# Bucket attention, soft mixture of experts and tanh layer: another order for weight loads and weight splits

## The edit

- Halves 19 to 31 take other slots: 19 waits for the first group of layer 1 (slot 3), 20 and 21 for the second, 22 to 25 for the third, 26 to 29 for the fourth, 30 and 31 for the first steps of layer 2.
- w_out is loaded where w_in was, during the last pair of heads, and w_in behind half 31, in four loads of 512 columns.
- w_out is split by ScalarE (`woh`) and VectorE (`wol`) between layer 1 and the first hidden tile; GpSimd has no part in it, nor in the series of J = 0, which VectorE computes.
- The first 512 columns of `wst` are made in four tiles of 128 columns with `sot` repeated over 128 columns (`first_columns`); the other three parts go through `pcs` in one float32 matmul each (`fold_parts`), within the first steps J.
- For J < 12 the hidden tiles have three PSUM banks, since the fourth holds the parts; `gh` and `gl` have 6 buffers for 8.

```diff
-NG = 8
+NG = 6
 AHEAD = 5
-WO_FIRST = 4
+RING3 = 12
...
-    win = sb("win", [P, KT, F2])
+    wo_raw = nc.alloc_sbuf_tensor_at("wo_raw", [P, FT, 512], F32, offset=region_a)
+    wol = sb("wol", [P, FT, 512], F32R)
...
-    sot = sb("sot", [P, KT, SLOTS])
+    sot = sb("sot", [P, KT, P])
...
     at[0] = region_r
     gh = sb("gh", [P, NG, CH], F32R)
+    gl_a = sb("gl_a", [P, 2, CH], F32R)
     woh = sb("woh", [P, FT, 512], F32R)
-    wol = sb("wol", [P, FT, 512], F32R)
-    wo_raw = nc.alloc_sbuf_tensor_at("wo_raw", [P, FT, 512], F32, offset=region_r + 2 * 4 * KT * 512 + 4 * FT * 512)
+    win = sb("win", [P, KT, F2])
     assert at[0] <= end <= 229368, (at[0], end)
 
     at[0] = region_x
-    wph = sb("wph", [P, 4, 512], F32R)
-    wpl = sb("wpl", [P, 4, 512], F32R)
+    pcs = sb("pcs", [P, 512])
+    at[0] = region_x + 4 * KT * 512
+    gl_b = sb("gl_b", [P, 4, CH], F32R)
     ost = sb("ost", [P, 4, 512])
     assert at[0] <= region_lg
-    at[0] = region_a
+    gl = [gl_a[:, n] for n in range(2)] + [gl_b[:, n] for n in range(4)]
     nb = 4
-    gl = sb("gl", [P, NG, CH], F32R)
     at[0] = second_parity
     wst = sb("wst", [P, F2], F32R)
...
+    second_turn = [RING, RING + 1, RING + 2, 3, 6, 7, 8, 9, 10, 11, 12, 13, 14, 15]
+
     def place_of(n):
 
         if n < RING:
             return n, 1
-        turn, m = divmod(n - RING, 9)
-        return (RING + m, turn + 1) if m < 3 else (OWN + m - 3, turn + 2)
+        if n < 30:
+            s = second_turn[n - RING]
+            return s, 1 if s >= RING else 2
+        return RING + n - 30, 2
...
+
+        def bank_of(J):
+
+
+            if J < RING3:
+                return J % 3, J - 3
+            return (J - RING3 + 3) % 4, J - 4 if J > RING3 else None
...
-                if n >= RING:
-                    if n < RING + 3:
-                        sp.wait_ge(si_done, 1)
-                    elif n < RING + 9:
-                        sp.wait_ge(l1_done, 3 if n < RING + 5 else 4)
-                    else:
-                        sp.wait_ge(l2_done, n - RING - 8)
+                if RING <= n < 19:
+                    sp.wait_ge(si_done, 1)
+                elif 19 <= n < 30:
+                    sp.wait_ge(l1_done, 1 if n < 20 else 2 if n < 22 else 3 if n < 26 else 4)
+                elif n >= 30:
+                    sp.wait_ge(l2_done, n - 29)
                 sp.dma_start(slot[s], src).then_inc(ring_loaded[s], 16)
...
-            sp.dma_start(win[:, :, :], w_in_r).then_inc(win_loaded, 16)
+            sp.dma_start(wo_raw[:, :, :], w_out_r).then_inc(wo_loaded, 16)
             sp.wait_ge(s_ready, UNITS * PAIRS)
             for n in range(OWN, OWN + 3):
                 load_half(n)
             sp.wait_ge(x_stored, OUT_ALL)
-            for n in range(OWN + 3, RING + 3):
+            for n in range(OWN + 3, 32):
                 load_half(n)
-            for n in range(RING + 3, 32):
-                load_half(n)
-            for g in range(4):
-                load_wo(g)
+            sp.wait_ge(l2_done, 8)
+            for n in range(4):
+                load_win(n)
...
-            def wo_high(j):
-                pool.wait_ge(wo_loaded[j // 4], 16)
-                pool.tensor_copy(woh[:, j], wo_raw[:, j]).then_inc(wo_hi, 1)
-
-            def wo_low(j):
-                pool.wait_ge(wo_hi, j + 1)
-                pool.tensor_tensor(wol[:, j], wo_raw[:, j], woh[:, j].bitcast(F32), ALU.subtract).then_inc(wo_lo, 1)
-
-            pool.wait_ge(hid_t, 2)
-            for j in range(WO_FIRST):
-                wo_high(j)
-                wo_low(j)
-            for J in range(STEPS):
+            for J in range(1, STEPS):
                 series(J)
-                if WO_FIRST <= J < FT:
-                    wo_low(J)
...
                 r = J % nb
                 act.wait_ge(h_ready, J + 1)
+                h = hb[bank_of(J)[0]]
+                if J > nb:
+                    act.wait_ge(uu_done, J - nb)
                 if J >= nb:
-                    act.wait_ge(uu_done, J - (nb - 1))
                     act.wait_ge(cp_done, J - (nb - 1))
-                act.activation(sq[:, r], hb[r], ACT.Square).then_inc(sq_done, 1)
-                act.activation(th[:, r], hb[r], ACT.Tanh)
+                act.activation(sq[:, r], h, ACT.Square).then_inc(sq_done, 1)
+                if J:
+                    act.activation(th[:, r], h, ACT.Tanh)
                 act.wait_ge(sq_done, J + 1)
                 act.activation(uu[:, r], sq[:, r], ACT.Copy, scale=C5, bias=C3).then_inc(qq_done, 1)
+                if J == 0:
+                    act.activation(th[:, r], h, ACT.Tanh)
                 act.activation(mk[:, r], sq[:, r], ACT.Relu, scale=1.0, bias=small[:, 255:256]).then_inc(mk_done, 1)
 
             def high(J):
                         act.wait_ge(mm_done, c * FT + FT)
                     act.activation(ost[:, s], ob[s], ACT.Copy).then_inc(out_a, 1)
 
+            def first_hi(i):
+                act.wait_ge(wp_done, i + 1)
+                act.activation(wst[:, i * P:(i + 1) * P], ob[i][:, 0:P], ACT.Copy).then_inc(wst_hi, 1)
+
             def split_hi(n):
-                act.wait_ge(wp_done, n + 1)
-                act.activation(wst[:, n * 512:(n + 1) * 512], ob[n], ACT.Copy).then_inc(wst_hi, 1)
+                act.wait_ge(wp_done, 4 + n)
+                act.activation(wst[:, n * 512:(n + 1) * 512], hb[3], ACT.Copy).then_inc(wst_hi, 1)
 
             def wo_high(j):
-                act.wait_ge(wo_loaded[j // 4], 16)
                 act.activation(woh[:, j], wo_raw[:, j], ACT.Copy).then_inc(wo_hi, 1)
 
-            def part_high(n):
-                act.wait_ge(part_done, n + 1)
-                act.activation(wph[:, n], part_bank[n], ACT.Copy).then_inc(part_hi, 1)
-
-            part_high(0)
-            part_high(1)
-            split_hi(0)
-            split_hi(1)
+            act.wait_ge(wo_loaded, 16)
+            for j in range(8, FT):
+                wo_high(j)
+            act.wait_ge(hid_t, 2)
+            for j in range(4):
+                wo_high(j)
+            act.wait_ge(l2_done, 4)
+            for j in range(4, 8):
+                wo_high(j)
+            first_hi(0)
+            first_hi(1)
             for J in range(STEPS):
                 c, j = divmod(J, FT)
                 if j == COPY_AT and c:
...
                     copy_out(c - 1)
                 elementwise(J)
                 if J == 0:
-                    part_high(2)
-                    part_high(3)
+                    first_hi(2)
+                    first_hi(3)
                 if J == 1:
-                    split_hi(2)
-                    split_hi(3)
+                    split_hi(1)
                 if lagged(J) is not None:
                     high(lagged(J))
-                if WO_FIRST <= J < FT:
-                    wo_high(J)
+                if J == 4:
+                    split_hi(2)
+                if J == 8:
+                    split_hi(3)
             for J in range(STEPS - LAG, STEPS):
                 high(J)
             act.wait_ge(out_stored, (CHUNKS - 1) * 64)
...
                                             cst[r0:r0 + 32, c].bitcast(F32), ALU.subtract)
                 ins.then_inc(cst_ready, 1)
 
+            def wo_low(j, n):
+                dve.wait_ge(wo_hi, n + 1)
+                dve.tensor_tensor(wol[:, j], wo_raw[:, j], woh[:, j].bitcast(F32), ALU.subtract).then_inc(wo_lo, 1)
+
+            for n in range(FT):
+                wo_low((n + 8) % FT, n)
+
             dve.wait_ge(l2_done, 16)
             dve.tensor_copy(so[:, :], b23[:, 512:1024]).then_inc(so_ready, 1)
             dve.wait_ge(sot_done, 1)
-            dve.tensor_copy(sot[:, :, :], b01[:, 0:KT * SLOTS].rearrange("p (k s) -> p k s", k=KT)).then_inc(sot_ready, 1)
+            dve.tensor_copy(sot[:, :, :], b01[:, 0:512].rearrange("p (k s) -> p k s", k=KT)).then_inc(sot_ready, 1)
 
...
             def low(J):
                 dve.wait_ge(gh_done, J + 1)
-                dve.tensor_tensor(gl[:, J % NG], gg[:, J % nb], gh[:, J % NG].bitcast(F32), ALU.subtract).then_inc(gl_done, 1)
+                dve.tensor_tensor(gl[J % NG], gg[:, J % nb], gh[:, J % NG].bitcast(F32), ALU.subtract).then_inc(gl_done, 1)
 
             def tanh_and_g(J):
 
                 r = J % nb
-                dve.wait_ge(uu_done, J + 1)
-                dve.scalar_tensor_tensor(gg[:, r], uu[:, r], 1.0, hb[r], ALU.add, ALU.mult).then_inc(tt_done, 1)
-                if lagged(J) is not None:
+                h = hb[bank_of(J)[0]]
+                if J == 0:
+                    dve.wait_ge(qq_done, 1)
+                    dve.tensor_tensor(uu[:, r], uu[:, r], sq[:, r], ALU.mult).then_inc(first_series, 1)
+                    dve.wait_ge(first_series, 1)
+                else:
+                    dve.wait_ge(uu_done, J)
+                dve.scalar_tensor_tensor(gg[:, r], uu[:, r], 1.0, h, ALU.add, ALU.mult).then_inc(tt_done, 1)
+                if J > 1 and lagged(J) is not None:
```

(144 more changed lines are left out.)

## The computation

```python
def _attn_ref(q, k, v, proj):        # q, k, v: (2, 8, 768, 64)
    mask = q_bucket[:, :, :, None] == k_bucket[:, :, None, :]   # buckets from the signs of q @ proj and k @ proj
    scores = np.where(mask, scale * np.matmul(q, k.transpose(0, 1, 3, 2)), -1000000000.0)
    return np.matmul(softmax(scores), v)

def _moe_ref(x, phi, w1, w2):        # x: (1536, 512), phi: (512, 32), w1: (8, 512, 1024), w2: (8, 1024, 512)
    logits = x @ phi
    slot_input = softmax(logits, axis=0).T @ x            # 8 experts x 4 slots
    slot_out[e] = np.maximum(slot_input[e] @ w1[e], 0.0) @ w2[e]
    return softmax(logits, axis=1) @ slot_out

def _moe2_ref(x, w_in, w_out):       # w_in: (512, 2048), w_out: (2048, 512)
    h = x @ w_in
    return (h - np.tanh(h)) @ w_out
```

## Where the time went without the edit

| what | value |
|---|---|
| time, median of 3 runs | 503.81 us (503.26 to 504.44) |
| the profiled execution: its own time, its span | 507.32 us, 505.5 us |
| granted TensorE clock, mean over the span | 0.983 |
| TensorE (PE) busy | 460.6 us, 91% |
| VectorE (DVE), ScalarE (ACT), GpSimd (POOL) busy | 365.3, 338.6, 187.3 us |
| share of DMA in 286 to 294 us, in stretches of 2 us | 0.51, 0.01, 0.00, 0.65 |
| the same in 296 to 298, 320 to 330 and 336 to 338 us | 1.04, 1.05, 1.04 |
| granted clock in 345 to 350, 350 to 355, 355 to 360 us | 0.81, 0.50, 1.00 |
| last output matmul ends, before the last copy (L773) | 501.6 us |

### Its profile

The page is one execution under the profiler, slowest core; times in us unless marked ns, Lnnn a source line. Parts: engine busy times, 40 slices in busy tenths (PEclk is TensorE's granted clock), DMA queues, the critical chain, the costliest instruction groups (busy, mean ns, idle before and its releaser), DMA issues.

```text
span 505.5 us, 9699 instructions
## 1 busy us (share of the span) xinstructions
PE 460.6 (91%) x3483; PEld 356.5 (71%) x3483; DVE 365.3 (72%) x760; ACT 338.6 (67%) x663; POOL 187.3 (37%) x220
## 2 busy tenths in 40 slices
PE   1599999999999999999998986875998899999996
PEld 0488888798888888888876331433666687888885
DVE  2478777878777878777974530027999999998992
ACT  3277786877777777786651120028989899999971
POOL 1044250523415144251000100055999865546530
PEclk9999999999999999999999996997999999999999
DMA  8544719267291754317139789980000020002002
GB/s 199 143 97 119 253 46 284 76 145 238 69 291 43 194 182 105 98 43 276 67 126 366 259 311 388 387 328 1 1 1 0 1 83 3 1 1 84 0 3 83
DMA packets 32304, 68.16 MB, mean 135 GB/s; under 512 B 3328, under 2 KB 5504, under 8 KB 31744
## 3 DMA queue, kind: packets, MB, share of 16 engines
q1 hardware_dynamic: 32256, 67.54, 42.4%
HBM read 58.09 MB, written 3.15 MB: 121 GB/s over the span
## 4 chain that ended last, share of the span: by engine, by line
PE 79%; DMA 8%; DVE 5%; ACT 3%; issue 2%; SPq 1%; POOL 0%; DVEq 0%; ACTq 0%
PE b L862 13%; PE b L846 12%; PE b L1024 9%; PE b L1026 8%; PE b L1025 8%; PE b L835 8%; PE b L836 6%; DMA ring_b<-in_w 6%; PE b L949 3%; PE b L818 2%; PE b L1010 2%; PE b L874 2%; DMA qk<-bits 1%; DVE st L620 1%; PE b L906 1%
## 5 line engine op out<-in xcount | busy, mean ns | idle before, releaser
L620 DVE TENSOR_REDUCE st<-b 128x1 f32<-128x768 f32 x96 | 91.4, 952 | 51.0 <-PE b L836 50.8
L441 ACT ACTIVATE probs<-b,st 128x768 f32<-128x768 f32 x96 | 94.9, 989 | 35.8 <-DVE st L623 34.9
L384 POOL TENSOR_TENSOR uu<-uu,sq 128x256 f32<-128x256 f32 x96 | 86.2, 919 | 46.9 <-ACT uu L501 46.9
L846 PE MATMUL b<-const,probs 128*128 128x128 f32 x576 | 84.2, 278 | 1.0 <-DVE pt L632 0.5
L1024 PE MATMUL b<-woh,gh 128*128 128x512 f32 x192 | 77.2, 402 | 7.4 <-issue 4.6
L835 PE MATMUL b<-qk 96*128 96x384 f32 x192 | 75.6, 394 | 5.9 <-DMA qk<-bits 5.9
L846 PEld LDWEIGHTS b<-const,probs 128*128 128x128 f32 x576 | 69.4, 143 | 9.8 <-DVE pt L632 5.2
L1026 PE MATMUL b<-woh,gl 128*128 128x512 f32 x192 | 75.8, 395 | 0.0
L1025 PE MATMUL b<-wol,gh 128*128 128x512 f32 x192 | 75.7, 394 | 0.0
L862 PE MATMUL b<-pt,vn 128*64 128x128 f32 x1152 | 73.5, 277 | 0.7 <-ACT pt L452 0.7
L862 PEld LDWEIGHTS b<-pt,vn 128*64 128x64 f32 x1152 | 61.9, 137 | 15.1 <-ACT pt L452 9.0
(11 more groups left out here) (109 smaller groups left out, 685.9 us busy)
## 6 DMA issues: line engine op xcount, KB each, us to landing
ring_b<-in_w SPq DMA_DIRECT2D x16, 1024.0 KB, 10.0
ring<-in_w SPq DMA_DIRECT2D x10, 1024.0 KB, 8.1
raw<-in_k SPq DMA_DIRECT2D x32, 192.0 KB, 3.8
raw<-in_q SPq DMA_DIRECT2D x32, 192.0 KB, 4.2
ring_x<-in_w SPq DMA_DIRECT2D x6, 1024.0 KB, 12.8
win<-in_w_in SPq DMA_DIRECT2D x1, 4096.0 KB, 12.6
wo_raw<-in_w_out SPq DMA_DIRECT2D x4, 1024.0 KB, 14.7
vn<-in_v SPq DMA_DIRECT2D x8, 384.0 KB, 5.2
```

Of the source, the lines that this page charges most:

```text
L384: ins = pool.tensor_tensor(uu[:, r, cols], uu[:, r, cols], sq[:, r, cols], ALU.mult)
L441: act.activation(probs[:, h].rearrange("p (a n) -> p a n", a=2), score[h][:, :].rearrange("p (a n) -> p a n", a=2)[:, :, 0:HALF], ACT.Exp, ...
L620: dve.tensor_reduce(neg, score[h][:, :].rearrange("p (a n) -> p a n", a=2)[:, :, 0:HALF], AX.XY, ALU.max, negate=True).then_inc(max_done, 1)
L846: ins = pe.transpose(ptp[:, a * 512 + t * P:a * 512 + (t + 1) * P], probs[:, h, (3 * a + t) * P:(3 * a + t + 1) * P], ident[:, :])
```

## Timing with the edit

New time over old: 0.985, so faster.

The changed kernel takes 496.97 us (median of 4 runs, 495.93 to 499.37) against 504.12 us before (503.26 to 506.32): a ratio of 0.985, with a 95% interval of 0.9814 to 0.9886. At that ratio 7.6 us are gone (5.7 to 9.4 by the interval; the two medians differ by 7.2), where 14.8 were forecast; the time lies above the range of 485 to 494 us. The profiled executions differ by more, 505.5 to 496.0 us in span, because that of before (507.32 us) was 3.2 us above its median and that of after (497.75 us) 0.8 us.

The account below looks back on a forecast made before the run. Three limits in turn: the weight stream, the head behind it, then GpSimd's pace in steps 4 to 15. Gains of 11 and 6 less 2 us given back made 15, taking 503.8 to 489 us, range 485 to 494.

Parts of the forecast that it names:

- the stream and the head up to the first hidden matmul: From 293 to 331 us: weight stream runs on, half 31 about 5.7 us earlier; first hidden matmul near 331 for 339.3 us.
- GpSimd's pace in steps 4 to 15: Steps 4 to 15: GpSimd's two series pieces and one low half of w_out set the pace, 3.67 us a step.
- Wrong step 1: Head of layer 2: direct columns drop two splits; third group of products near 347.5 us, 11 us earlier.
- Wrong step 2: Steps 4 to 15: VectorE's pace, about 3.1 us, saves 6 us; fold matmuls and thinner buffers give back 2.
- Wrong step 3: Whole kernel: 15 us off the span, 505.5 to about 490.5 us, taken as time from 503.8 to 489 us.
- The other side of the forecast: First 12 steps: TensorE starved, 4.5 us each, half clock, w_in late; ends at 506 us. Slower by over 0.2%: chance 0.03.

## Afterwards

### Why the prediction was wrong: the direction right, half of the size

**The main cause of the measured outcome.** The kernel became 7.6 us faster because two things gave 12.3 us and the rest of the change took 4.8 us back. The weight stream lost its hole between 287 and 293 us: with the load waits of before put back alone, the kernel took 504.15 us, 0.997 of the kernel before for the changed kernel's 0.985, so the hole is worth 6.0 us. GpSimd lost the low halves of w_out in steps 4 to 15: with these put back alone, it took 504.29 us, ratio 0.998, so they are worth 6.8 us. With both put back it took 510.52 us, ratio 1.009 (1.006 to 1.013), slower than the kernel before. Each of these amounts is uncertain by some 2 us. The forecast had the two gains nearly right, 5.7 us for the stream and 6 for the steps. It failed on the rest, the reordered head and what moved out of it into the first steps: it counted another 5.3 us gained up to the third group of products (11 less 5.7) and 2 given back, 3.3 us to the good, where the runs show 4.8 us lost.

**Right: the stream and the head up to the first hidden matmul.** Half 31, the last 1 MB of weights, was forecast 5.7 us earlier, for the stretch in which no load moved. It landed at 323.1 us for 331.2 in the traces, 8.1 us earlier, of which 0.8 were there before layer 1 began; with the old waits it landed at 329.9. So the size was somewhat low. The first hidden matmul was forecast near 331 us and came at 328.8, 5.7 us behind the last half for 8.1 before. TensorE does not wait for w_in, which now follows the last half.

**Right: GpSimd's pace in steps 4 to 15.** The forecast took GpSimd's two series pieces and one low half, 3.67 us a step by their mean durations, as the limit; the groups of products in fact came every 3.58 us. Without the low halves GpSimd's idle time in 362 to 400 us went from nothing to 18.4 us, and from step 8 on the steps came every 2.95 to 3.05 us. With the low halves back on GpSimd they came every 3.57 to 3.60 us again.

**Wrong step 1, the size of the head's gain.** The third group of products was forecast near 347.5 us, 11 us earlier; it came at 351.4, 7.3 us earlier. The first hidden matmul and products(0) had both come 10.6 us earlier; products(1), at 347.3 us, came only 8.1 us earlier. VectorE had been named as what it waits for, but its queue was not added up: from the low half of tile 0 at 338.25 us to that of tile 1, which ended at 347.16, VectorE ran 8.9 us without a wait, with a 512-column split and the copy of a part of w_in's product (0.7 us each) among the work of three tiles, a predicated copy of 1.34 us and a low half of 1.27 us. (The same two operations took 0.74 and 0.69 us at other places of this stretch.) Another 0.8 us went between products(1) and (2), which took 4.1 us with the clock at half in its first 2 us. Before all this, VectorE's first series began at 333.6 us although its input was ready at 330.6, since the copy of a part stood ahead of it in the queue and waited 2.7 us for TensorE; what that cost no run shows. Moving the next part's copy and fold behind the low half brought products(1) 1.8 us nearer to the first hidden matmul, but the time changed by 0.7 us, within its uncertainty (497.03 us). With the last split moved as well (494.24 us for 495.02 with that split moved alone), steps 2 and 3 waited for VectorE, which was busy 4.9 of 5 us in 350 to 355 us and again in 355 to 360. So in these steps the amount of VectorE's work seems to count more than its order; only this one other order was tried, and no run took work off VectorE in these steps.

**Wrong step 2, "6 less, 2 given back" for the steps.** From the third group to step 16 the traces show 1.9 us gained (9.2 - 7.3), not 4. The forecast put the cost at the fold matmuls and thinner buffers; missing was a wait in ScalarE's queue. At its split of the last 512 columns ScalarE stood 4.0 us for the last fold matmul, which TensorE issues only behind the products of step 5, while the hidden tile of step 9 lay ready. The wait went on through GpSimd and VectorE to TensorE as 2.1 + 1.1 us. With that split moved one step later in ScalarE's queue alone, the kernel took 495.02 us, ratio 0.979: 2.9 us less, with an interval that still touches that of the changed kernel; the trace bears it out, as TensorE had no wait there at all and step 8 came 3.6 us earlier. That run keeps the three banks, so they are not the cause. The 2 us for the folds were about right in size: in that run TensorE worked without a wait from the third group to step 8 and took 2.3 us longer than six steps at the later pace of 2.95 us, for the matmuls of the last part and of the last fold and one more hidden matmul that now stand there.

**Wrong step 3, the base.** The 15 us were worked out against the profiled execution of before and taken off the median. That execution took 507.32 us, so its own time less 15 is 492.3 us and not 489; the median is 504.12. The two profiled spans differ by 9.5 us, the times by the ratio by 7.6; some 2 us of what was counted in the traces was that one execution's own. Of these, 0.8 us lie ahead of layer 1; where the rest lies is open, as there is no second trace of the kernel before. With the spans the account closes: of the 5.5 us by which 9.5 falls short of 15, the head's is 3.7 (7.3 for 11) and that of the steps 2.1 (1.9 for 4), and 0.3 came back behind step 16.

**The other side of the forecast.** The bad case had the three banks and VectorE starve TensorE at 4.5 us a step and the clock fall. A weak form came: steps 1 to 6 took (364.87 - 347.30) / 5 = 3.5 us each and the granted clock was 0.66 in 345 to 350 us. The fall of the clock seems to have cost little there: with the copy, fold and low half of the first steps moved, the clock stayed at 1.00, and step 2 still came 4.4 us behind step 1, for 4.1 in the changed kernel, as it then waited for VectorE.

What stays open: of the 4.8 us that the rest of the change costs, 2.9 are probably the split's place in ScalarE's queue; that was measured with both gains in place, but the run with both undone has the same wait, 5.2 us long. The other 2 were not taken apart. In the trace with both gains undone products(0) still starts 5.5 us earlier than before (1.8 of them from ahead of layer 1), and by step 7 all of it is lost, in the stretch where parts, folds and splits now share the queues with the steps.

### What to carry to other kernels

Work that leaves the head of a loop and goes into its first steps is not gone: add it up per engine for those steps, as the engine that feeds the bottleneck may have no room for it. And in a queue that runs ahead of another, an instruction that waits for the slower one belongs behind the work that is ready: one place later in ScalarE's queue was worth 2.9 us. And when the profiled execution lies 3 us above the median, take a sum from its rows off its own time, not off the median, and expect part of a difference between two such executions to be theirs alone (here 2 of 9.5 us).

### What the runs showed of the hardware

Taking the low halves of w_out off GpSimd made what stayed faster too. In 362 to 400 us a series piece took 1,185 ns on average before and 761 after. VectorE's rows of the same two stretches, first of the kernel before, then of the changed one:

```profile
L763 DVE COPY_PREDICATED gg<-mk,th 128x512 f32<-128x512 int32 x11 | 14.2, 1287 | 0.0
L751 DVE TENSOR_TENSOR gl<-gg,gh 128x512 fp32r<-128x512 f32 x11 | 12.5, 1132 | 0.0
L757 DVE SCALAR_TENSOR_TENSOR gg<-uu,b 128x512 f32<-128x512 f32 x11 | 7.5, 678 | 0.0
```

```profile
L765 DVE TENSOR_TENSOR gl_b<-gg,gh 128x512 fp32r<-128x512 f32 x8 | 7.2, 899 | 0.0
...
L777 DVE SCALAR_TENSOR_TENSOR gg<-uu,b 128x512 f32<-128x512 f32 x12 | 8.2, 680 | 4.8 <-POOL uu L393 4.8
```

The predicated copy fell from 1,287 to 803 ns (12 of them after), the low half of g from 1,132 to 899 in this row and to 789 in the four that write `gl_a`; the instruction that reads one input from PSUM (`b`) stayed at 678 and 680. In these two traces a single predicated copy takes either 0.73 to 0.77 or 1.28 to 1.34 us in the steps, nothing between; the low half of g takes anything from 0.68 to 1.27 us. In the run with the low halves of w_out back on GpSimd, GpSimd worked on one of them from 346.04 to 347.78 us, and a predicated copy that started on VectorE at 346.56 us took 1.84 us, to 348.40. The Trainium skill (SBUF — State Buffer, "SBUF: two separate sides") says that a VectorE instruction with two SBUF inputs and a GpSimd instruction that reads SBUF lock a shared port pair against each other for a whole instruction. The longer durations beside GpSimd and the unchanged PSUM reader agree with that rule; no run isolates it.

TensorE's clock shows in the distance between matmul starts of the changed kernel: 0.43 us at 347.9 to 349.1 us, where the granted clock was 0.50, and 0.23 us from 349.5 us on, where it was back at 1.00, the levels of 1.2 and 2.4 GHz. It had fallen between 346 and 347 us. TensorE had waited 0.94 us before products(0) and 1.36 us before a hidden matmul at 344.84 us. In the run with the copy, fold and low half of the first steps moved the clock stayed at 1.00 although TensorE had the same two waits, so they alone do not explain the fall.
